# Expert shares multiplied into the hidden rows, expert outputs held with features on rows

**Profile.** How to read it: one execution, slowest core, us unless ns; L and a number is a source line. 1 busy time by engine, 2 the same in 40 slices (tenths; PEclk the granted TensorE clock), 3 DMA queues, 4 the chain that set the end, 5 groups by cost and what they waited for, 6 DMA issues and landing times.

```text
span 1366.1 us, 21107 instructions
## 1 busy us (share of the span) xinstructions
PE 1353.2 (99%) x7190; PEld 1207.8 (88%) x7190; DVE 863.9 (63%) x1625; ACT 494.4 (36%) x1015; POOL 394.7 (29%) x297
## 2 busy tenths in 40 slices
PE   8999999999999999999999999999999999999999
PEld 6778999999999999999999999999999998888888
DVE  6768676656655555565655555565565578666666
ACT  6863224333322222333332222333333245443332
POOL 2340322222333322222233332222223210233320
PEclk9999999999999999999999999999999999999999
DMA  7501000101011110000001110000000110011102
GB/s 257 207 32 32 32 31 32 32 31 32 32 35 43 46 31 31 31 31 31 31 31 45 38 41 31 31 31 31 32 32 31 48 46 1 31 32 46 36 13 93
DMA packets 19090, 60.73 MB, mean 44 GB/s; under 512 B 2624, under 2 KB 3648, under 8 KB 18496
## 3 DMA queue, kind: packets, MB, share of 16 engines
q1 hardware_dynamic: 19008, 59.80, 12.9%
HBM read 56.64 MB, written 3.15 MB: 44 GB/s over the span
## 4 chain that ended last, share of the span: by engine, by line
PE 96%; DVE 2%; ACT 1%; POOL 0%; issue 0%; DMA 0%; POOLq 0%; ACTq 0%; DVEq 0%
PE bank L1385 16%; PE bank L1386 16%; PE bank L1387 16%; PE bank L1326 14%; PE bank L1329 14%; PE bank L1328 14%; PE bank L1470 2%; PE bank L1455 2%; PE bank L1435 2%; PE bank L1479 0%; PE bank L1588 0%; POOL bias L360 0%; PE bank L1289 0%; DVE bank L1030 0%; DMA cnt_i<-counts 0%
## 5 line engine op out<-in xcount | busy, mean ns | idle before, releaser
L1385 PE MATMUL bank<-w_hi,hid_hi 128*128 128x512 f32 x960 | 374.5, 390 | 1.3 <-DVE hid_lo L1035 1.3
L1386 PE MATMUL bank<-w_lo,hid_hi 128*128 128x512 f32 x960 | 373.8, 389 | 0.0
L1387 PE MATMUL bank<-w_hi,hid_lo 128*128 128x512 f32 x960 | 373.7, 389 | 0.0
L1113 DVE SCALAR_TENSOR_TENSOR acc<-bank,prob,acc 128x512 f32<-128x512 f32 x336 | 252.0, 750 | 178.1 <-PE bank L1387 176.3
L416 POOL TENSOR_TENSOR w_lo<-raw_up,w_hi 128x1024 fp32r<-128x1024 f32 x40 | 97.2, 2430 | 787.0 <-ACT w_hi L446 787.0
L1326 PE MATMUL bank<-xT_hi,w_hi 128*128 128x384 f32 x704 | 237.8, 338 | 4.4 <-issue 2.3
L1329 PE MATMUL bank<-xT_hi,w_lo 128*128 128x384 f32 x704 | 237.2, 337 | 0.0
L1328 PE MATMUL bank<-xT_lo,w_hi 128*128 128x384 f32 x704 | 236.7, 336 | 0.0
L554 ACT COPY spare<-bank 128x384 f32<-128x384 f32 x72 | 34.5, 479 | 527.1 <-PE bank L1329 527.1
L1385 PEld LDWEIGHTS bank<-w_hi,hid_hi 128*128 128x128 f32 x960 | 180.2, 188 | 37.9 <-issue 2.0
L1387 PEld LDWEIGHTS bank<-w_hi,hid_lo 128*128 128x128 f32 x960 | 180.2, 188 | 37.6
(11 more groups left out here) (123 smaller groups left out, 1513.3 us busy)
## 6 DMA issues: line engine op xcount, KB each, us to landing
raw_up<-w_up SPq DMA_DIRECT2D x40, 512.0 KB, 3.2
raw_dn<-w_down SPq DMA_DIRECT2D x40, 512.0 KB, 3.3
k_sb<-k_band SPq DMA_DIRECT2D x6, 512.0 KB, 6.9
v_sb<-v_band SPq DMA_DIRECT2D x6, 512.0 KB, 7.7
y<-acc SPq DMA_DIRECT2D x12, 256.0 KB, 2.1
q_sb<-qT SPq DMA_DIRECT2D x8, 256.0 KB, 4.6
k_sb<-k_band SPq DMA_DIRECT2D x2, 1024.0 KB, 10.9
v_sb<-v_band SPq DMA_DIRECT2D x2, 1024.0 KB, 13.0
```

The source lines that it names most:

```text
L1113: last = nc.vector.scalar_tensor_tensor(out=acc[:, i, :], in0=y, scalar=share, in1=acc[:, i, :], op0=ALU.mult, op1=ALU.add)
L1385: pe.matmul(dst, hi, w2_hi[:, j % 2, f, :], start=(f == 0), stop=False)
L1386: pe.matmul(dst, hi, w2_lo[:, j % 2, f, :], start=False, stop=False)
L1387: last = pe.matmul(dst, lo, w2_hi[:, j % 2, f, :], start=False, stop=(f == 1))
```

**Old kernel.**

| | before |
|---|---|
| median of three runs | 1367.95 us (1367.39 to 1368.0) |
| the profiled execution, its own time | 1367.98 us |
| its span, from the first to the last instruction | 1366.1 us |
| TensorE matmuls, busy | 1353.2 us (99%), 7190 instructions |
| VectorE (DVE) busy | 863.9 us (63%) |
| ScalarE (ACT) busy | 494.4 us (36%) |
| GpSimd (POOL) busy | 394.7 us (29%) |
| mean granted TensorE clock | 0.999 |

**Computes.**

```python
def _moe_ref(x, w_gate, w1, w2):            # N, D, E, F = 1536, 512, 8, 1024
    logits = x @ w_gate
    logits = logits - logits.max()
    P = np.exp(logits)
    for _ in range(8):
        P /= P.sum(1, keepdims=True) + 1e-09
        P /= P.sum(0, keepdims=True) + 1e-09
        P *= N / E
    out = np.zeros((N, D), dtype=np.float32)
    for e in range(E):
        h = np.maximum(x @ w1[e], 0.0)
        ye = h @ w2[e]
        out += P[:, e:e + 1] * ye
    return out

def _moe2_ref(x, w_in, w_out):              # d_ff = 2048
    h = x @ w_in
    g = h * (1.0 / (1.0 + np.exp(-1.702 * h)))
    return g @ w_out
```

**Patch.**

- In `down` of the experts the weights become the stationary operand and the hidden rows of 512 tokens the moving one. A tile of `acc` then has 128 features on its rows and 512 tokens in its columns: tiles 0 to 3 are the first 512 tokens of batch 0, 4 to 7 the last 256 of both batches, 8 to 11 the first 512 of batch 1. The number and size of these matmuls stay.
- The shares of experts 1 to 7 are multiplied into the hidden rows, in place in PSUM, together with the relu (`share_product`, eight for a piece). ScalarE's high part becomes a copy, and VectorE's low part a subtraction. The sum of expert 0 is scaled by GpSimd. The addition into `acc` is a plain one.
- The table of shares is turned by TensorE once, written to DRAM (`prob_d`), and read back spread over all 128 partitions, once for each expert.
- The turns of `acc` before piece 32 are gone; four of the twelve low parts of the new tokens are made by GpSimd.
- Piece 1 uses the seven-product scheme. The first piece's weights have buffers of their own and are rounded inside the attention branch; the plain products of both batches of piece 0 stand in the branches, and the wait for the first steps on the gate's logits moves from ahead of batch 1 to its third part; the mixing of tokens begins ahead of the copies of the logits.

```diff
+        w1_hi = sb(ctx, "w1_hi", [P, 2, 7, 2, P], F32R)
+        w1_lo = sb(ctx, "w1_lo", [P, 2, 7, 2, P], F32R)
...
-        PLAIN = (0, 1, MS, MS + 1)
+        PLAIN = (0, MS, MS + 1)
...
-            return 4 * (s - 1) if not isinstance(s, int) or s < MS else 4 * (s - 3)
+            return 4 * s if not isinstance(s, int) or s < MS else 4 * (s - 2)
...
+        X2_POOL = (1, 3, 5, 7)
...
+            def load_shares(e):
+
+                table = prob_d.rearrange("(t e) p -> e t p", e=E)
+                table = table[e:e + 1] if isinstance(e, int) else table[bass.ds(e, 1)]
+                sp.dma_start(shares.rearrange("p (t n) -> p t n", n=P), table.to_broadcast([P, TT, P]))\
+                    .then_inc(s_pb, 16)
+
...
+            load_shares(1)
+            first_shares(0)
+            first_shares(1)
+            sp.wait_ge(s_scl, 4)
+            first_shares(2)
+            for j in range(1, PIECES):
+                load_weights(1, j)
+            with sp.Fori(2, E) as e:
+                load_weights(e, 0)
+                sp.wait_ge(s_act, e * (8 * PIECES) - 8 * PIECES)
+                load_shares(e)
+                for j in range(1, PIECES):
+                    load_weights(e, j)
+            with sp.Fori(E, NX) as e:
                 for j in range(PIECES):
                     load_weights(e, j)
...
+            for i in range(TT):
+                c = i // SUB
+                pool.wait_ge(s_pb0[c], 32 if c == 1 else 16)
+                pool.wait_ge(s_yev, (PIECES - 1) * TT + i + 1)
+                pool.tensor_tensor(out=acc[:, i, :], in0=acc[:, i, :], in1=shares0[:, c % 2, :], op=ALU.mult)\
+                    .then_inc(s_scl, 1)
+            for j in range(1, PIECES):
+                split_weights(PIECES + j, j)
+            with pool.Fori(2, E) as e:
                 for j in range(PIECES):
                     split_weights(e * PIECES + j, j)
...
+                pool.wait_ge(s_x2hi, i + 1)
+                pool.tensor_tensor(out=chunk(xT_lo[:, k, :], c), in0=flat(acc[:, i, :], c),
+                                   in1=f32(chunk(xT_hi[:, k, :], c)), op=ALU.subtract).then_inc(s_x2p, 1)
             for s in range(MS, NS):
                 split_weights(s, s, plain=s in PLAIN)
...
+                                    round_up(0, 0, plain=True)
...
+            def shared(s, j, b):
+
+                g = s * 2 + b
+                copy_pair(g, j, b)
+                first_part(s, j, b, 0)
+                copy_sum(g, j, b)
+                for n in range(1, 4):
+                    first_part(s, j, b, n)
...
-            def expert(e, first=False, last=False):
+            act.wait_ge(s_pturn, 1)
+            nc.scalar.copy(lmax_diag[0:TT * E, :], spot(PIECES - 1, 3)[0:TT * E, 0:P]).then_inc(s_pcopy, 1)
...
+            def expert(e, last=False):
...
+                    shared(s, j, 0)
+                    shared(s, j, 1)
                     weights(s + 1, j + 1, plain=last and j == PIECES - 1)
...
-            expert(1, first=True)
-            with act.Fori(2, E - 1) as e:
+            with act.Fori(1, E - 1) as e:
                 expert(e)
             expert(E - 1, last=True)
...
+            for i in range(TT):
+                c, k = divmod(i, SUB)
+                act.wait_ge(s_yev, (MS - 1) * TT + i + 1)
+                nc.scalar.copy(chunk(xT_hi[:, k, :], c), flat(acc[:, i, :], c)).then_inc(s_x2hi, 1)
...
+            def to_first_piece():
+
+                mixes[0] = 0
+                difference(0, B12, B11)
+                less(0, B22, mix_x)
+                copy_logits(1)
+                mix_rest(0, 0, 0)
+                relu_rest(0, 0, 0, 0)
+                copy_logits(2)
+                relu_rest(0, 0, 0, 1)
+                relu_rest(0, 0, 0, 2)
+
...
+            def share_product(g, j, b, n):
+
+                tile, at = parts(j, b)[ORDER[n]], b * S + ORDER[n] % 2 * TH
+                dve.wait_ge(s_add, g * 5 + (n + 2))
+                nc.vector.scalar_tensor_tensor(out=tile, in0=tile, scalar=0.0, in1=shares[:, at:at + TH],
+                                               op0=ALU.max, op1=ALU.mult).then_inc(s_act, 1)
...
+            def product_group(s, j, b, product):
+
                 g = s * 2 + b
                 add_pair(g, j, b)
-                gelu_product(g, j, b, 0)
...
-                gelu_product(g, j, b, 3)
+                product(g, j, b, 3)
                 gelu_rest(g, j, b, 2)
                 gelu_rest(g, j, b, 3)
...
                     dve.wait_ge(s_yev, s * TT + (i + 1 - TT))
-                    if e is None:
-                        last = nc.vector.tensor_tensor(out=acc[:, i, :], in0=y, in1=acc[:, i, :], op=ALU.add)
-                    else:
+                    if e is not None:
                         dve.wait_ge(s_scl, i + 1)
-                        share = prob[:, i, e:e + 1] if isinstance(e, int) else prob[:, i, bass.ds(e, 1)]
-                        last = nc.vector.scalar_tensor_tensor(out=acc[:, i, :], in0=y, scalar=share,
-                                                              in1=acc[:, i, :], op0=ALU.mult, op1=ALU.add)
+                    last = nc.vector.tensor_tensor(out=acc[:, i, :], in0=y, in1=acc[:, i, :], op=ALU.add)
                     last.then_inc(s_yev, 1)
...
-                    for b in range(B):
-                        relu_plain(s, s, b)
...
-                    relu_group(s, s, 1)
+                    mix_last_rest(1, 0)
+                relu_group(s, s, 0)
+                if ROUNDS[rounds[0]][1] == "up":
+                    next_sink(rounds[0])
+                relu_group(s, s, 1)
                 outputs(s, s, 0)
...
             def expert(e, last=False):
+                dve.wait_ge(s_pb, e * 16)
                 for j in range(PIECES):
                     s = e * PIECES + j
                     for b in range(B):
-                        relu_group(s, j, b)
-                    outputs(s, j, 0, e=e)
+                        product_group(s, j, b, share_product)
                     if last and j == PIECES - 1:
-                        outputs(s, j, 1, range(1), e=e)
-                        for t in range(1, TB):
-                            second_tokens(range(0 if t == 1 else t, t + 1))
-                            outputs(s, j, 1, range(t, t + 1), e=e)
+                        for i in range(TT):
+                            outputs(s, j, i // TB, range(i % TB, i % TB + 1), e=e)
...
+            def second_tokens(i):
+
+                if i not in X2_POOL:
+                    c, k = divmod(i, SUB)
+                    dve.wait_ge(s_x2hi, i + 1)
+                    nc.vector.tensor_tensor(out=chunk(xT_lo[:, k, :], c), in0=flat(acc[:, i, :], c),
+                                            in1=f32(chunk(xT_hi[:, k, :], c)), op=ALU.subtract).then_inc(s_x2lo, 1)
 
...
+                if s != 0:
                     pe.wait_ge(s_yev, s * TT - (0 if b else 4))
...
+                experts = not isinstance(s, int) or s < MS
                 pe.wait_ge(s_w2lo, s + 1)
                 pe.wait_ge(s_hlo, g * 4 + 4)
                 for t in range(TB):
                     if b == 0 and t >= 4:
-                        pe.wait_ge(s_hlo, g * 4 + (4 + t - 3))
+                        pe.wait_ge(s_hlo, g * 4 + (7 if experts else 4 + t - 3))
                     if b == 1 and t >= 2:
                         pe.wait_ge(s_yev, s * TT + (t - 1))
                     if b == 1 and t == TB - 1 and held is not None:
                         held()
                     dst = spot(j, DOWN[b][t])[:, :]
+                    c, k = divmod(b * TB + t, SUB)
                     for f in range(2):
+                        if experts:
+                            dst = flat(spot(j, DOWN[b][t])[:, :], c)
+                            rows = slice(k * P, (k + 1) * P)
+                            w_hi, w_lo = w2_hi[:, j % 2, f, rows], w2_lo[:, j % 2, f, rows]
+                            x_hi, x_lo = ((x[:, :, f, BANK:S] if c == 1 else x[:, c // 2, f, 0:BANK])
+                                          for x in (hid_hi, hid_lo))
+                            pe.matmul(dst, w_hi, x_hi, start=(f == 0), stop=False)
+                            pe.matmul(dst, w_hi, x_lo, start=False, stop=False)
+                            last = pe.matmul(dst, w_lo, x_hi, start=False, stop=(f == 1))
+                            continue
                         hi, lo = hid_hi[:, b, f, t * P:(t + 1) * P], hid_lo[:, b, f, t * P:(t + 1) * P]
                         pe.matmul(dst, hi, w2_hi[:, j % 2, f, :], start=(f == 0), stop=False)
                         pe.matmul(dst, hi, w2_lo[:, j % 2, f, :], start=False, stop=False)
...
+            def turn_shares():
+
+                pe.wait_ge(s_sink, SINK_BASE + 8 * SINK_ROUNDS)
+                pe.transpose(spot(PIECES - 1, 3)[0:TT * E, 0:P], prob[:, :, :].rearrange("p t e -> p (t e)"),
+                             ident[:, :]).then_inc(s_pturn, 1)
 
...
```

(137 more changed lines are left out.)

144 lines of the change are left out of this document (55 added, 89 removed).

**Estimate beforehand.** TensorE was taken to bound the kernel, its matmuls busy for 1353.2 of 1366.1 us. Gains of 5 + 2.1 + 3.1 + 1.5 = 11.7 us, with a possible cost of 1 us, led to 1357 us, range 1352 to 1364.

**Outcome.** The kernel now needs 1.3% more time.

| | before | after |
|---|---|---|
| median | 1367.74 us (4 runs, 1367.39 to 1368.0) | 1384.83 us (4 runs, 1384.73 to 1386.17) |
| span of the profiled execution | 1366.1 us | 1382.9 us |
| TensorE matmuls, busy | 1353.2 us (99%) | 1358.4 us (98%) |
| VectorE busy | 863.9 us (63%) | 950.7 us (69%) |
| GpSimd busy | 394.7 us | 425.7 us |

The ratio is 1.0128, 95% interval 1.0116 to 1.0141: the changed kernel is slower by 17 us, where 11 us less were forecast.

A forecast was written before the change was run, and what follows sets the result against it.

The forecast's parts named there:

- 48 turns of `acc` gone: Turns of `acc` removed: twelve push the next matmul by 1.2 us, so 48 cost about 5 us.
- 12 matmuls fewer in piece 1: Up of piece 1 loses 12 of its 96 matmuls, at 0.17 us each: 2.1 us gained.
- Trip of the shares: At the start of expert 1, the trip through DRAM and GpSimd's scaling of expert 0 may cost 1 us.
- Eight products a piece on VectorE: In 28 pieces, products of about 0.56 us each, off the path with a slack of about 0.4 us.
- this very chain plus a sigmoid: The dense layer's chain, taken as model for the expert pieces; it waits 0.34 us there in each piece.
- Waits of 3.1 us at piece 0 gone: Waits before piece 0's first matmuls (0.8 us) and ahead of its second batch (2.3 us) should go.
- 1.5 of 2.5 us of waits around piece 32 gained: Waits of 1.3 and 1.2 us around pieces 32 to 34: splitting new tokens earlier gains 1.5 us.
- The forecast's own way to the slow side: Chain 0.5 us too slow in each of 28 pieces, start of expert 1 waits 3 us: 1373 us.
- the gains of 4.6 us: The forecast gains of 3.1 us from waits at piece 0 and 1.5 us around pieces 32 to 34.

**Why the prediction was wrong.**

The main cause of the 17 us is the way of the shares. Multiplying them into the hidden rows makes the experts wait for a table that goes through DRAM, once, and lengthens a chain of small operations in every expert piece. With the shares of expert 1 left out and other rows, ready in DRAM from the start, read in their place, the kernel took 1375.0 us and not 1384.8, so the trip is 9.9 us. With ScalarE's copies and VectorE's pair sum of batch 1 moved ahead of the last parts of batch 0, it took 1378.2 us, so the chain is 6.6 us. The two lie in separate stretches of the trace, and each edit removed what its stretch had lost: up of piece 4, the first of expert 1, went from 24.1 to 14.9 us, and the stretch from down of piece 4 to up of piece 31 from 843.4 to 836.0 us (835.9 before the change). In the rest of the trace gains of 7.5 us and losses of 7.4 us cancel. By the forecast the rest should have gained 11.7 us.

- **48 turns of `acc` gone, 5 us: right where they stood, but hardly any of it was left at the end.** The two parts that held them, down of piece 31 and up of piece 32, are shorter by 2.8 and 2.7 us. Down of piece 32 is 4.6 us longer, for which see the last point, so TensorE comes to piece 33 only 0.9 us sooner.
- **12 matmuls fewer in piece 1, 2.1 us: right in its stretch**, 16.73 to 14.69 us.
- **Trip of the shares, "may cost 1 us": wrong, it cost 9.5 us of the span.** This is the step that failed most. The trip had no term of its own worked out. Its spread read has 1536 pieces of 512 bytes and lands in 12 to 14 us. With 6 KB pieces it landed in about 4 us, but the wait ahead of TensorE was still 4.8 us and not 6.8, for the eight writes that this layout needed took 6.4 us in the queue. Rows of the kernel before showed 3.2 us for a load of 512 KB, but in pieces of 4 KB. VectorE stands still for the shares already ahead of the pair sum, which doesn't need them; whether a later wait helps wasn't tried. TensorE stood still 6.8 us and then ran 5 us at a granted clock of 0.50, its 1.2 GHz level.
- **Eight products a piece on VectorE, off the path with 0.4 us of slack: wrong, about 0.22 us are lost in each of 27 pieces**, 7.5 us with a few longer waits. The forecast took the dense layer's chain for "this very chain plus a sigmoid", looked only at the pair sum, and gave no working for the 0.4 us. The dense layer's ScalarE copies batch 1's partial products ahead of its last high part; the experts' stream in the diff copies them behind it. With that order alone put right, the time stayed at 1384.8 us, because the postponed high part then held VectorE up 0.8 us before the pair sum. Both orders together gave back 7.4 of the 7.5 us. It was a lack of order, not of VectorE's time: the eight products run at 0.56 us each, as forecast.
- **Waits of 3.1 us at piece 0 gone: half right, and given back with interest.** The wait of 2.3 us ahead of batch 1 and half of the 0.8 us went, and down of piece 0 began 3.4 us earlier. It then took 22.8 us and not 16.8. VectorE reached the last low parts of piece 0 at 123.5 us and not 124.3, only 0.8 us sooner, while TensorE wanted them 3.4 us sooner. GpSimd was idle there before the change; now it makes the low parts of piece 1's weights and the sums of piece 2's, and beside it VectorE's operations on SBUF took 1.4 to 3.1 us and not 0.96. Seven of them lost 6.9 us in all. ScalarE's first copies into `acc` now stand behind the rounding of batch 1's mixed tokens and began at 129.0 us; before they stood ahead of it and began at 122.1. Of the 6 us, 2.4 are TensorE's wait for low parts, 1.8 its wait for ScalarE's copies into `acc`, and 1.8 a stretch at half clock between the two. With GpSimd's sums held back four operations of VectorE took 0.96 us again, and TensorE was past both waits 1.7 us sooner. But the clock then fell to 0.50 behind the second wait, which cost 1.6 us, and the stretch stayed at 22.8 us. What GpSimd's long operations cost TensorE, and what ScalarE's order, is open: no run took either away.
- **1.5 of 2.5 us of waits around piece 32 gained: wrong, down of piece 32 is 4.6 us longer.** Behind the last expert VectorE's chain sets most of the time: from its first product of piece 32 to the first matmul of piece 33 it is 32.4 us before and 31.8 us after. And that product came hardly sooner, 25.3 us behind the start of down of piece 31 and not 25.5, though TensorE had 48 turns less to do. Two low parts of the new tokens took 2.3 us each beside GpSimd and not 0.7, and VectorE stood idle 3.7 us while ScalarE rounded weights and loaded the sigmoid's table. Moving the sigmoids ahead of those weights started VectorE 2.5 us earlier in the piece but put GpSimd beside the mixing, and the kernel took 1388.5 us. The collision was shown; what each part is of the 4.6 us wasn't.

VectorE's share of down of piece 32, in the kernel before and then in the changed one (busy time of TensorE's matmuls and weight loads, VectorE, ScalarE and GpSimd, then the granted clock):

```profile
1123.00:1142.30 19.30, 16.76 (x74) 13.29 (x73) 17.71 (x23) 9.94 (x20) 0.00 (x0) 1.00 0.00 1
```

```profile
1135.20:1159.20 24.00, 19.75 (x75) 14.97 (x74) 22.25 (x28) 12.06 (x22) 0.00 (x0) 0.86 0.00 0
1149.00:1153.00 4.00, 4.00 (x10) 3.13 (x11) 3.86 (x5) 2.03 (x5) 0.00 (x0) 0.50 0.00 0
```

VectorE is busy for 17.71 of 19.30 us before and for 22.25 of 24.00 us after. The granted clock falls behind TensorE's waits here too. It costs little: in the kernel with expert 1's shares ready its low stretch was about half as long, and the part took 23.3 and not 23.9 us.

The forecast's own way to the slow side, a chain 0.5 us too slow in 28 pieces and 3 us at expert 1, named both places and gave 1373 us. It sized the first too high and the second too low, and still counted the gains of 4.6 us that turned into losses.

**What to carry to other kernels.**

When an operation joins a chain between engines, write down each engine's stream at the point where one batch hands over to the next, and find every operation of the next batch that stands behind the new one; a similar stage is a proxy only if its streams are in the same order. Price a new trip through DRAM by the length of its pieces as well as its bytes, and look which operations stand behind the wait for it without reading the data. An edit that takes a wait away can also move a stretch of low clock to where it costs, so compare the stretch and not only the time. Waits that a faster TensorE leaves behind are gains only if the engine that it waited for has time to spare in that stretch.

**What the runs showed of the hardware.**

- A spread read of 768 KB landed in 12.0 to 14.3 us in pieces of 512 bytes, and in 3.7 to 4.1 us in pieces of 6 KB. The Trainium skill, page "DMA: Bandwidth & Descriptors", section "Specifications", gives 512 B as the least transfer for the full rate; the measurement decides here, since pieces of just that size ran at 0.28 of the speed of 6 KB ones by the medians, 13.2 and 3.7 us.
- VectorE's operation with two SBUF inputs of 128x768 took 0.96 us alone, and up to 3.07 us beside a GpSimd operation on SBUF, while its operations with a PSUM input stayed at 0.56 us. The Trainium skill, page "SBUF — State Buffer", section "Who interferes with whom", says that a VectorE instruction with two SBUF inputs contends with a GpSimd instruction that reads SBUF. It also says that in VectorE's 2-port modes, which `tensor_scalar` can enter, whoever issues first has the shared ports for the whole instruction and the other is blocked. The trace agrees for the long ones: VectorE's small `tensor_scalar` into `lmax_diag`, 0.29 us in the kernel before, began 0.2 us behind a GpSimd operation of 2.43 us and lasted 2.30 us. Beside GpSimd's short sums each VectorE operation took 1.38 us, and the sums themselves 1.34 and not 0.74 us, so there both were delayed.
